# Both turns of a pair in one slot of the first stage, and five places in the order of work

### Which function is being tuned?

```python
scores = q @ k.T / sqrt(64)          # per batch and head
scores = where((0 <= i - j) & (i - j < 64), scores, -1e9)
attn = exp(scores - max) / (sum + 1e-9)
x = (attn @ v) as 2304 x 512
x = ((x @ w1) * (x @ w2)) @ w3 @ w_out    # 512 -> 1024, 1024 -> 1024, 1024 -> 512
h = x @ w_in                              # 512 -> 2048
out = maximum(0.01 * h, h) @ w_out2       # 2048 -> 512
```

### What does the change do?

In the first stage, both steps of a pair are turned in the slot of the odd step; the even step goes to `ps_more` as before, the odd one to `ps_values`, after the values of the pair before are copied out of it. The second stage turns as before. At the start the first piece of `w_out` is copied to its high part by VectorE, not ScalarE, with a semaphore of its own. Five places in the order of work change: the weight sums of unit 5 on GpSimd, two splits of chunk parts (`XS_HI_NEXT` and a sum in `XS_LO_NEXT`), low splits of rounds 10 and 11 (`AB_LO`), and the stores of a round where slot 3 of the next round holds values.

```diff
--- before.py
+++ after.py
@@ -82,9 +82,10 @@
 EXPS_A, EXPS_B, RECIP, TURN, VALUES = 2, 3, 4, 8, 9
 
 
-SCORED, VALUED = {}, {}
+SCORED, TURNED, VALUED = {}, {}, {}
 for _g in range(NSTEP):
     SCORED[_g] = SCORES0[_g - _g % 2] if _g < CSTEPS else SCORES[_g - _g % 2]
+    TURNED[_g] = SCORES0[_g | 1] + TURN0 if _g < CSTEPS else SCORES[_g] + TURN
     VALUED[_g] = SCORES0[_g | 1] + VALUES0 if _g < CSTEPS else SCORES[_g | 1] + VALUES
 
 PIECES = []
@@ -138,7 +139,7 @@
 P0_HI = {2: (0, 0), 3: (0, 1), 5: (1, 0), 6: (1, 1), 9: (2, 0), 10: (2, 1), 12: (3, 0), 13: (3, 1)}
 P0_LO = {3: (0, 0), 4: (0, 1), 6: (1, 0), 8: (1, 1), 10: (2, 0), 11: (2, 1), 13: (3, 0), 14: (3, 1)}
 AB_LOAD = {(0, 2): (4,), (0, 6): (5,), (0, 10): (6,), (1, 1): (7,), (9, -1): (8, 9), (10, -1): (10, 11), (11, 8): (12, 13)}
-AB_SUMS = {slot_of(0, 7): 4, slot_of(0, 10): 5, slot_of(1, 1): 6, slot_of(1, 4): 7}
+AB_SUMS = {slot_of(0, 7): 4, slot_of(0, 13): 5, slot_of(1, 1): 6, slot_of(1, 4): 7}
 AB_HI = {(1, 0): (4, 0), (1, 2): (4, 1), (1, 4): (5, 0), (1, 8): (5, 1),
          (2, 0): (6, 0), (2, 2): (6, 1), (2, 4): (7, 0), (2, 8): (7, 1),
          (9, 5): (8, 0), (9, 7): (8, 1), (9, 9): (9, 0), (9, 11): (9, 1),
@@ -146,14 +147,14 @@
 AB_LO = {(1, 1): (4, 0), (1, 4): (4, 1), (1, 5): (5, 0), (1, 11): (5, 1),
          (2, 1): (6, 0), (2, 4): (6, 1), (2, 5): (7, 0), (2, 11): (7, 1),
          (9, 6): (8, 0), (9, 11): (8, 1), (10, 1): (9, 0), (10, 4): (9, 1),
-         (10, 6): (10, 0), (10, 11): (10, 1), (11, 1): (11, 0), (11, 4): (11, 1)}
+         (10, 6): (10, 0), (11, 1): (10, 1), (11, 4): (11, 0), (11, 5): (11, 1)}
 
 XS_HI_FIRST = {2: P6, 3: P3, 4: P7, 7: P4}
 XS_HI_LAST = {3: P2, 5: P1, 8: P5, 12: P6}
-XS_HI_NEXT = {1: P3, 2: P7, 7: P4}
+XS_HI_NEXT = {1: P3, 3: P7, 7: P4}
 XS_LO_FIRST = {0: "t2", 1: "t3", 2: P6, 4: P3, 5: P7, 6: "t4", 8: P4}
 XS_LO_LAST = {4: P2, 6: P1, 7: "t1", 9: P5, 11: "t2"}
-XS_LO_NEXT = {-1: P6, 0: "t3", 3: P3, 4: P7, 5: "t4", 8: P4}
+XS_LO_NEXT = {-1: P6, 2: "t3", 3: P3, 4: P7, 5: "t4", 8: P4}
 
 TYEARLY = 10
 TY_LOAD = {(9, 6): (0, 1), (10, 3): (2, 3), (10, 8): (4, 5), (11, 2): (6, 7), (11, 5): (8, 9), (11, 9): (TYEARLY + 2,), (11, 11): (TYEARLY + 3,)}
@@ -293,7 +294,7 @@
         ps_scores = [ps_pair[:, :].rearrange("p (h b k) -> p h b k", h=HP, b=2)[:, :, b] for b in range(2)]
         ps_more = ctx.enter_context(nc.psum_tensor("ps_more", [P, 512], F32))
         ps_v = ctx.enter_context(nc.psum_tensor("ps_values", [P, 512], F32))
-        ps_turned = ps_more[:, :].rearrange("p (h k) -> p h k", h=HP)
+        ps_turned = [ps[:, :].rearrange("p (h k) -> p h k", h=HP) for ps in (ps_more, ps_v)]
         ps_heads = ps_v[:, :].rearrange("p (h b q) -> p h b q", h=HP, b=2)
 
         wsum_dram = nc.dram_tensor("wsum_between", (KF, P, DM), F32, kind="Internal").ap()
@@ -323,6 +324,7 @@
 
         piece_in = [sem(f"piece_in{i}") for i in range(PRAW)]
         piece_hi = sem("piece_hi")
+        first_hi = sem("first_hi")
         piece_lo = sem("piece_lo")
         wprod_used = sem("wprod_used")
         wsum_done = [sem(f"wsum_done{i}") for i in range(4)]
@@ -413,6 +415,10 @@
             alpha = ((ps_s, ps_t), (acc[2], acc[3]))[r % 2][s]
             gamma, beta = (ps_v, ps_more)[s], acc[s]
             return (alpha, gamma, alpha, beta, alpha, gamma, alpha)[i]
+
+        def turned_place(g):
+
+            return ps_turned[g % 2 if g < CSTEPS else 0]
 
         def piece_dest(i, part):
 
@@ -684,7 +690,7 @@
                         load_qk(g)
                     if VALUED[g - 2] == n - 1:
                         load_v(g)
-                if r > 0 and m == 3:
+                if r > 0 and m == (4 if slot_of(r, 3) in VALUED.values() else 3):
                     store_p(r - 1)
                     store_p_late(r - 1)
                 for f in AB_LOAD.get((r, m), ()):
@@ -831,7 +837,7 @@
 
             def turn_copy(g):
                 act.wait_ge(turned, g + 1)
-                act.activation(probs[g % 4], ps_turned, ACT.Copy).then_inc(pt_done, 1)
+                act.activation(probs[g % 4], turned_place(g), ACT.Copy).then_inc(pt_done, 1)
 
             def exps(g, pairs):
                 r, w = g % 2, width(g)
@@ -972,11 +978,10 @@
             for i in (1, 3):
                 act.dma_start(piece_raw[i], wo[PIECES[i][1]]).then_inc(piece_in[i], 16)
             act.dma_start(mask_s[:, :], masks).then_inc(mask_in, 16)
-            for i in pieces_for(0):
-                split_piece(i)
+            split_piece(0)
             for k in range(WSLOTS):
                 for g in range(CSTEPS):
-                    if SCORES0[g] + TURN0 == k - 1:
+                    if TURNED[g] == k - 1:
                         turn_copy(g)
                 for i in pieces_for(k + 1):
                     split_piece(i)
@@ -999,7 +1004,7 @@
             for n, (r, i, s) in enumerate(AB_SEQ):
                 q, m = r // ROUNDS, n - slot_of(r, 0)
                 for g in range(CSTEPS, NSTEP):
-                    if SCORES[g] + TURN == n:
+                    if TURNED[g] == n:
                         turn_copy(g)
                     if g % 2 == 0 and VALUED[g] == n - 1:
                         values_copy(g)
@@ -1177,7 +1182,10 @@
             dve.memset(probs[0][:, :, BQ:KW], 0.0).then_inc(probs_zero, 1)
 
             def split_piece(i):
-                dve.wait_ge(piece_hi, i + 1)
+                if i == 1:
+                    dve.wait_ge(first_hi, 1)
+                else:
+                    dve.wait_ge(piece_hi, max(i, 1))
                 dve.tensor_tensor(piece_dest(i, 1), piece_raw[i % PRAW], piece_dest(i, 0).bitcast(F32),
                                   ALU.subtract).then_inc(piece_lo, 1)
 
@@ -1459,6 +1467,8 @@
                 dve.tensor_tensor(lo, t_source(k), hi.bitcast(F32), ALU.subtract).then_inc(t_lo, 1)
 
 
+            dve.wait_ge(piece_in[1], 16)
+            dve.tensor_copy(piece_dest(1, 0), piece_raw[1]).then_inc(first_hi, 1)
             for i in pieces_for(0):
                 split_piece(i)
             for k in range(WSLOTS - 1):
@@ -1666,7 +1676,7 @@
         def _(pe):
             def values(g):
                 pe.wait_ge(v_in[g % 2], 16 * (g // 2 + 1))
-                pe.wait_ge(pt_done, g + 1)
+                pe.wait_ge(pt_done, (g | 1) + 1)
                 pe.wait_ge(x_done, g - g % 2)
                 for h in range(H):
                     d = slice(h % 2 * D, (h % 2 + 1) * D)
@@ -1680,9 +1690,12 @@
                 if g == 0:
                     pe.wait_ge(probs_zero, 1)
                 pe.wait_ge(probs_done, g + 1)
-                pe.wait_ge(pt_done, g)
+                if g % 2 and g < CSTEPS:
+                    pe.wait_ge(x_done, g - 1)
+                else:
+                    pe.wait_ge(pt_done, g)
                 for u in range(HP):
-                    last = pe.transpose(ps_turned[:, u], probs[g % 4][:, u], ident[:, :])
+                    last = pe.transpose(turned_place(g)[:, u], probs[g % 4][:, u], ident[:, :])
                 last.then_inc(turned, 1)
 
             def scores(g):
@@ -1704,7 +1717,7 @@
                     if SCORED[g] == k:
                         scores(g)
                 for g in range(CSTEPS):
-                    if SCORES0[g] + TURN0 == k:
+                    if TURNED[g] == k:
                         turn(g)
 
             def attention(n):
@@ -1717,7 +1730,8 @@
 
             def first_slot():
                 w, m_hi, m_lo = w3_ring[0], wo_s[:, 0, 0], wo_s[:, 0, 1]
-                pe.wait_ge(piece_hi, 2)
+                pe.wait_ge(piece_hi, 1)
+                pe.wait_ge(first_hi, 1)
                 for m in range(4):
                     pe.matmul(acc[m][:, :], w[:, 0, m * P:(m + 1) * P], m_hi, start=True, stop=False)
                     if m == 0:
@@ -1782,7 +1796,7 @@
 
             def turns(k):
                 for g in range(CSTEPS, NSTEP):
-                    if SCORES[g] + TURN == k:
+                    if TURNED[g] == k:
                         turn(g)
 
             def ab_product(k, r, i, s):
```

### Where does the old version spend its time?

The page is one execution under the profiler, slowest core; times in us unless marked ns, Lnnn a source line. Parts: engine busy times, 40 slices in busy tenths (PEclk is TensorE's granted clock), DMA queues, the critical chain, the costliest instruction groups (busy, mean ns, idle before and its releaser), DMA issues.

```text
span 730.9 us, 13803 instructions
## 1 busy us (share of the span) xinstructions
PE 721.8 (99%) x5032; PEld 697.3 (95%) x5032; DVE 530.2 (73%) x833; ACT 417.5 (57%) x889; POOL 101.2 (14%) x122
## 2 busy tenths in 40 slices
PE   8999999999999999999999999999999999999998
PEld 7888899999899999999999999999999999999998
DVE  5988888797767679798778968669789655445452
ACT  5876677646564345656546656456677544544541
POOL 3433564413333110000000000000000000000000
DMA  9884677545654589988857988987996468778773
GB/s 324 296 300 164 208 233 239 190 163 183 197 172 172 184 300 393 313 279 322 296 178 291 323 281 295 359 285 248 377 375 244 130 181 241 206 215 232 207 202 116
DMA packets 96835, 181.13 MB, mean 248 GB/s; under 512 B 7936, under 2 KB 55680, under 8 KB 96768
## 3 DMA queue, kind: packets, MB, share of 16 engines
q1 hardware_dynamic: 90032, 166.62, 68.6%
q10 hardware_dynamic: 6736, 13.63, 5.2%
HBM read 111.80 MB, written 68.42 MB: 247 GB/s over the span
## 4 chain that ended last, share of the span: by engine, by line
PE 62%; ACT 0%; issue 0%; DVE 0%
PE acc L405 10%; PE acc L407 9%; PE acc L406 9%; PE ps_pair L405 5%; PE ps_pair L407 5%; PE ps_pair L406 5%; PE ps_more L407 3%; PE ps_more L405 3%; PE ps_values L405 3%; PE ps_values L407 3%; PE ps_more L406 3%; PE ps_values L406 3%; ACT arena L952 0%; DVE arena L1364 0%
## 5 line engine op out<-in xcount | busy, mean ns | idle before, releaser
L405 PE MATMUL acc<-parts,weights_a 128*128 128x384 f32 (+1 forms) x320 | 112.0, 350 | 0.9 <-DVE arena L1390 0.6
L407 PE MATMUL acc<-parts,weights_a 128*128 128x384 f32 (+1 forms) x320 | 109.5, 342 | 0.0
L405 PE MATMUL acc<-parts,weights_b 128*128 128x384 f32 x320 | 109.1, 341 | 0.3 <-DVE arena L1328 0.3
L406 PE MATMUL acc<-parts,weights_a 128*128 128x384 f32 (+1 forms) x320 | 109.3, 342 | 0.0
L407 PE MATMUL acc<-parts,weights_b 128*128 128x384 f32 x320 | 107.1, 335 | 0.0
L406 PE MATMUL acc<-parts,weights_b 128*128 128x384 f32 x320 | 107.0, 334 | 0.0
L1459 DVE TENSOR_TENSOR parts<-raw_c,parts 128x768 fp32r<-128x768 f32 x64 | 61.2, 958 | 60.2 <-ACT parts L957 60.1
L957 ACT ACTIVATE parts<-raw_c 128x768 fp32r<-128x768 f32 x64 | 54.0, 846 | 67.9 <-DMA raw_c<-g_between 65.5
L405 PEld LDWEIGHTS acc<-parts,weights_a 128*128 128x128 f32 x320 | 60.1, 188 | 5.2 <-issue 2.2
L840 ACT ACTIVATE arena<-arena,negmax 128x128 f32<-128x128 f32 (+1 forms) x144 | 55.2, 386 | 13.3 <-DVE negmax L1230 13.2
L405 PEld LDWEIGHTS acc<-parts,weights_b 128*128 128x128 f32 x320 | 60.1, 188 | 1.8 <-issue 1.2
(11 more groups left out here) (212 smaller groups left out, 1761.9 us busy)
## 6 DMA issues: line engine op xcount, KB each, us to landing
g_between<-arena SPq DMA_DIRECT2D x75, 384.0 KB, 4.8
raw_c<-g_between SPq DMA_DIRECT2D x64, 384.0 KB, 3.4
arena<-p_between SPq DMA_DIRECT2D x42, 384.0 KB, 5.2
arena<-qk_steps SPq DMA_DIRECT2D x36, 384.0 KB, 5.0
arena<-v_steps SPq DMA_DIRECT2D x36, 256.0 KB, 3.8
p_between<-arena SPq DMA_DIRECT2D x24, 384.0 KB, 4.8
x_between<-arena ACTq DMA_DIRECT2D x21, 384.0 KB, 5.6
arena<-x_between SPq DMA_DIRECT2D x21, 384.0 KB, 5.6
```

The lines of the kernel that those rows point to most:

```text
L405: eng.matmul(out_ap, w_hi, m_hi, start=start, stop=False, skip_group_check=resumed)
L406: eng.matmul(out_ap, w_hi, m_lo, start=False, stop=False, skip_group_check=resumed)
L407: return eng.matmul(out_ap, w_lo, m_hi, start=False, stop=stop, skip_group_check=resumed)
```

### How long did it take before?

| | |
|---|---|
| median of 3 runs | 733.97 us (733.32 to 737.0) |
| profiled execution | 732.78 us, span 730.9 us |
| TensorE matmul busy | 721.8 us (99%) |
| VectorE busy | 530.2 us (73%) |
| ScalarE busy | 417.5 us (57%) |
| GpSimd busy | 101.2 us (14%) |
| DMA | 181.13 MB, mean 248 GB/s |
| granted TensorE clock | 1.00 |

### What did the forecast say?

The prediction took TensorE to bound the kernel everywhere, busy 721.8 of 730.9 us. Its terms, 0.3 + 0.2 + 2.9 = 3.4 us, were rounded down to a gain of 3.0 us, giving 731.0 us, range 729.4 to 733.2.

### What happened to the run time?

New time over old: 0.9961, so close to no change.

The changed kernel takes 731.53 us (median of 7 runs, 730.8 to 732.07), the kernel before 735.01 us beside it (7 runs, 733.32 to 737.0). The ratio is 0.9961, 95% interval [0.9946, 0.9977]: 0.4% faster. The ratio is an estimate from the single runs and can differ by about 0.1% from that of the two medians (0.9953 here). The profiled execution took 731.58 us, span 729.7 us, against 732.78 us and 730.9 us before: 1.2 us, less than half of the difference of the medians. The kernel before was profiled in one of its shortest executions, and one pair of traces alone would have told too small a story.

The account below looks back on a forecast made before the run.

Parts of the forecast that it names:

- gave them 0.3 us: First stage: turning both steps in the odd slot saves about 0.05 us for each of six pairs, 0.3 us in all.
- The start, 0.2 us: Start: VectorE's copy lets the first matmul begin near 5.5 us; of 0.5 us perhaps 0.2 us is left.
- the 0.71 us: Start: TensorE waits 0.71 us for ScalarE's second copy, which runs 5.35 to 5.96 us.
- Five waits, 3.6 us, of which four fifths stay won: Behind the first stage: waits of 0.9, 0.3, 1.5, 0.3 and 0.6 us, 3.6 us together; four fifths counted, 2.9 us.
- The 0.9 us term: Behind the first stage: TensorE's 0.9 us wait for a GpSimd normalisation behind weight sums that now come three slots later.
- The 1.5 us term: Behind the first stage: 1.5 us wait for a queries and keys load, queued behind stores before, now going first.
- The two of 0.3 us: Behind the first stage: two of the five TensorE waits counted as mendable, 0.3 us each.
- The 0.6 us at 277 us: Behind the first stage: the last listed of the five TensorE waits counted as mendable, 0.6 us.
- new small waits: Whole kernel: allowance for waits the change might add, for which the 3.4 us sum was rounded down to 3.0 us.

Follow-up runs that it names:

- the second trace of the kernel before: The kernel before, not changed in anything, as a run of its own: 734.04 against 733.85 us, ratio 1.0003.

### Why was the prediction right, and which of its steps were not?

**The outcome and its main cause.** The forecast was 731.0 us, between 729.4 and 733.2 us, with no difference beyond 0.5% as the likeliest outcome; the changed kernel takes 731.53 us, a ratio of 0.9961. The main cause is one wait of TensorE for a load of queries and keys at 185 us. In the kernel before that load stands behind three stores in SyncE's queue, and the change puts it ahead of them. In the four traces with the old order and the old turns TensorE's scores waited 1.52, 0.93, 0.99 and 0.41 + 1.29 us for it; in the three with the old order and the new turns 0.21 to 0.31 us; in the four with the load ahead of the stores not at all. Moving the stores alone gave 732.21 against 734.46 us (0.9971); the five changes of order without the first stage gave 731.51 against 733.75 us (0.9960), which cannot be told from the whole change. The two edits that leave the wait as it was, the start alone and the weight sums alone, gave nothing that can be told from zero (0.9989 and 1.0006).

**The first stage: small inside the whole change, not small alone.** The prediction read from ScalarE's waits that the turns did not hold up TensorE, and gave them 0.3 us; between 9 and 63 us they won 0.41 us. Alone, the turns took 732.16 against 733.75 us (0.9975), far more than that, because they also shorten the wait at 185 us, which the prediction did not see. So turns and store order pay for the same wait and do not add up.

Why the load lands earlier with the new turns is not shown; an earlier issue is not the reason. The load that the scores wait for was issued at 179.65 us with the turns alone and at 179.74 us in the second trace of the kernel before, and landed at 184.61 and 185.39 us. The traces hold one thing that fits. Among the transfers there is a single packet of instructions (16 KB, queue q8), which took 0.9 to 1.3 us here. With the old order and the old turns it began at 182.48 to 183.53 us, while the load was still coming in; the load then took 5.65 to 6.53 us from issue to landing, and in all four traces the next load in the queue landed before it. With the new turns the packet began at 184.14 to 184.57 us, with the load all but done; the load took 4.96 to 5.18 us, and the next one landed behind it. No run moved the packet alone.

**The start, 0.2 us: not there.** The prediction took ScalarE's second copy, for which TensorE waited 0.71 us, as a cost of every execution, and expected 0.2 us from giving that copy to VectorE. The low half of the first piece does hold up the second matmul until 5.61 us, as it said. But the 0.71 us belong to one trace, in which the first load landed late: in the five traces in which ScalarE makes both copies and could begin by 4.17 us, not at 4.82 us, TensorE began at 5.16 to 5.37 us without such a wait; with VectorE's copy it began at 4.96 to 5.16 us. The first matmuls also ran at 0.4 to 0.6 us each in the changed kernel, which the prediction took as fixed at 0.23 us, so its first slot ended 0.17 us later. The start alone gave 733.73 against 733.75 us, 0.9989 [0.9975, 1.0004].

**Five waits, 3.6 us, of which four fifths stay won: the total came near, the terms did not.** The 0.9 us term failed. The sums of unit 5 on GpSimd went three slots later and the wait at 91 us vanished, but the normalisation ten microseconds later ended at 101.38 us where it had ended at 101.20 us, and TensorE's wait there grew from 0.16 to 1.54 us. Alone the move gave 734.14 against 733.85 us. The 1.5 us term was the right one: 1.76 us of lead arose there in the traces (from -0.04 us at 184 us to -1.80 us at 187 us). The two of 0.3 us are gone in all four traces with the new splits and in no other, yet part of the lead at 158 us (-0.34 us) was lost by 184 us (-0.04 us). The 0.6 us at 277 us is gone, and one of 0.6 us stands at 260 us; the kernels with only the stores, only the turns or only the start changed also waited 0.2 to 0.4 us at 260 us and not at 277 us, though none of them has the new splits of rounds 10 and 11, so it is not shown that these splits end this wait. That the total is near the forecast is in part luck: the prediction added up 3.4 us from one trace, but the two profiled executions differ by 1.2 us only, and the rest of the measured difference lies in executions of the kernel before that were longer than the profiled one.

**What gives part back: later waits, the largest where stored results are read back at 300 us.** The last round of the second stage stores its results and the next stage reads them. All traces have TensorE losing ground between 290 and 407 us against the first trace of before. The changed kernel loses 0.97 us of its 2.19 us: 0.45 us at this place and 0.52 us up to 407 us, with a wait of 0.34 us for VectorE at 389 us among it. The first row is ScalarE's split that waits for the load of the stored results in the changed kernel, the second the matmul that waits behind it:

```profile
299.24 0.85 ACT L917 ACTIVATE parts<-arena 128x768 fp32r<-128x768 f32 x1 [4.28 <-DMA arena<-p_between]
...
304.76 0.41 PE L407 MATMUL ps_pair<-parts,weights_b 128*128 128x384 f32 x1 [0.29 <-ACT arena L904]
```

In the two traces of the kernel before, the same split began at 300.22 and 301.25 us:

```profile
300.22 0.85 ACT L911 ACTIVATE parts<-arena 128x768 fp32r<-128x768 f32 x1 [3.07 <-DMA arena<-p_between]
```

```profile
301.25 0.85 ACT L911 ACTIVATE parts<-arena 128x768 fp32r<-128x768 f32 x1 [4.82 <-DMA arena<-p_between]
```

The second of these had TensorE 0.71 us ahead at 290 us, and 0.02 us behind at 306 us. The prediction had rounded its sum down by 0.4 us for new small waits; this one place takes 0.45 us in the changed kernel.

**The spread was not foreseen.** The kernel before ranges from 732.25 to 737.53 us in one set of 23 runs, the changed one from 730.8 to 732.07 us in 7. With the stores moved, with the new turns, or with the orders alone, no run was above 734.0 us; with the start or the weight sums alone they reach 735.53 and 737.97 us. No execution above 734.4 us was profiled, so what the longest ones wait for is open; that both edits that shorten the wait at 185 us cut them off points to it, and does not show it. The clock that each run recorded says a little more. In 19 of 106 such runs of kernels that keep the long wait (the kernel before, and those with only the start or only the weight sums changed) the mean granted TensorE clock was 0.997 or 0.998, and these runs took 734.23 us or more; 16 of the 32 runs above 735 us are among them. In the 62 runs of the other kernels it was never below 0.999. A loss of 0.003 of the clock over 731 us is 2.2 us, an estimate. Whether a long wait lets the clock fall, or something else does, no trace shows. If only runs of 0.999 or more are counted, moving the stores gains 1.7 us (732.21 against 733.93 us) and the new turns 1.2 us (732.16 against 733.37 us), near the 0.93 to 1.70 us that TensorE was seen to wait.

### What carries over to other kernels?

Where an engine is 99% busy, look at what stands ahead of the longest remaining load in its issuing queue: one group of stores moved behind it gave most of the gain (0.9971, the whole change 0.9961, with intervals that overlap). A wait for one operation of an in-order engine is only mended if the next operation behind it also ends earlier; read the next wait for the same engine first. A wait that stands in one trace can be missing from the next, as the 0.71 us at the start was, so take the sizes from two traces before adding them up. And measure parts alone and left out, with the unchanged kernel beside them as a run of its own: two parts here pay for the same wait, and the difference of two traces (1.2 us) was a third of that of the medians (3.5 us).

### What did the runs show of the hardware that was not expected?

- The first 128x512 matmuls run at two spacings. In the changed kernel four intervals from 5.61 us on are 0.59, 0.43, 0.42 and 0.40 us before they fall to 0.23 us; 0.43 us for 512 columns is 1.2 GHz at one column per cycle, an estimate. In the kernel before all are 0.23 to 0.24 us behind the first, from 6.36 us on; in the kernel with only the first stage changed, already from 5.34 us (0.25 us, then 0.23 us). TensorE had been busy with small matmuls from 1.52 us to about 5.3 us in each of the eleven traces. Ten of them hold a record of the granted clock that begins, at full clock, between 5.10 and 7.65 us, each time less than 0.25 us before the first matmul from which the spacing is 0.23 us; before its first record a trace is printed as 1.00, so that figure says nothing of the first microseconds. The moment goes with no edit. The Trainium skill, "TensorE: Matmul & The Clock Gate", "Part 1: The HAM clock gate", gives 1.2 GHz cold and 2.4 GHz warm and says that the moment of the change varies from run to run. The slow spacing agrees; 0.23 us is 2.2 GHz by the same estimate, a little under the warm figure.
- The time of a whole execution goes with the landing of one load. In eleven traces the split of ScalarE that reads back the stored results began between 299.18 and 302.40 us, and the device time less that start was 431.8 to 432.6 us in all of them, though the times themselves spread from 731.42 to 734.37 us. That the load sets the time is not shown: in the first trace of the kernel before TensorE had no wait behind it.
- Two loads of the same size, issued within 0.1 us of the same moment (179.65 and 179.74 us), landed 0.78 us apart, at 184.61 and 185.39 us. In the second of these traces the next load in the queue had landed first, at 184.57 us.
- VectorE can be slower beside GpSimd. Its 128x384 operations from SBUF to SBUF (`arena<-arena`) took 0.54 to 0.56 us in all 94 cases in which GpSimd was idle in the first trace of the kernel before, and up to 1.22 us in the 17 in which GpSimd ran beside them. Those that read the result of a matmul (`arena<-acc,arena`) took 0.54 to 0.56 us in both cases.
